# Moving the first weight loads and stores, the token-block sums and the background rows' loads

**Profile.** How to read it: one execution, slowest core, us unless ns; L and a number is a source line. 1 busy time by engine, 2 the same in 40 slices (tenths; PEclk the granted TensorE clock), 3 DMA queues, 4 the chain that set the end, 5 groups by cost and what they waited for, 6 DMA issues and landing times.

```text
span 1190.5 us, 15212 instructions
## 1 busy us (share of the span) xinstructions
PE 1149.6 (97%) x5026; PEld 919.5 (77%) x5026; DVE 738.0 (62%) x1151; ACT 680.2 (57%) x1205; POOL 134.8 (11%) x162
## 2 busy tenths in 40 slices
PE   7886999999999999999999999999999999999998
PEld 2354878787777888888878888888788888888887
DVE  0544676778777677666555566555567555667665
ACT  4633566566666656555645556555556654556655
POOL 0442240102411000101000012000101000100000
PEclk9978999999999999999999999999999999999999
DMA  9977657555455665543445434545443454344530
GB/s 375 369 234 239 215 188 285 196 181 178 168 201 203 229 232 195 187 134 130 156 180 177 170 124 142 179 178 172 146 137 127 171 197 163 128 147 146 182 115 34
DMA packets 64057, 217.50 MB, mean 183 GB/s; under 512 B 6300, under 2 KB 25116, under 8 KB 62872
## 3 DMA queue, kind: packets, MB, share of 16 engines
q1 hardware_dynamic: 60587, 205.29, 49.7%
q0 software_dynamic: 2528, 10.39, 2.6%
q10 hardware_dynamic: 865, 0.86, 0.3%
HBM read 172.08 MB, written 44.43 MB: 182 GB/s over the span
## 4 chain that ended last, share of the span: by engine, by line
PE 82%; DMA 7%; DVE 4%; ACT 3%; issue 3%; SPq 1%; POOL 0%; ACTq 0%; DVEq 0%; POOLq 0%
PE pre L1363 15%; PE pre L1364 15%; PE pre L1365 15%; PE acc L1363 11%; PE acc L1365 11%; PE acc L1364 11%; DMA up_scratch<-ups 2%; PE pre L1335 2%; DMA x_fg<-x_dram 2%; DMA b_main<-a_scratch 1%; DMA d_in<-c_scratch 1%; ACT ring L1001 1%; DVE pre L1189 1%; DVE sig L1213 1%; PE pre L1296 1%
## 5 line engine op out<-in xcount | busy, mean ns | idle before, releaser
L1363 PE MATMUL pre<-area,ups 128*128 128x512 f32 (+1 forms) x840 | 333.9, 397 | 19.5 <-DVE pre L1189 7.2
L1219 DVE TENSOR_TENSOR ring<-sig,ring 128x512 fp32r<-128x512 f32 (+1 forms) x336 | 233.7, 704 | 172.8 <-ACT ring L1001 166.4
L1364 PE MATMUL pre<-area,ups 128*128 128x512 f32 (+1 forms) x840 | 326.6, 389 | 0.0
L1365 PE MATMUL pre<-area,ups 128*128 128x512 f32 (+1 forms) x840 | 326.2, 388 | 0.0
L1001 ACT CAST ring<-sig 128x512 fp32r<-128x512 f32 (+1 forms) x336 | 205.0, 612 | 196.9 <-DVE sig L1213 196.9
L1363 PE MATMUL acc<-ring,downs 128*128 128x512 f32 (+1 forms) x672 | 260.5, 388 | 2.8 <-DVE ring L1219 2.5
L1365 PE MATMUL acc<-ring,downs 128*128 128x512 f32 (+1 forms) x672 | 259.6, 386 | 0.0
L1364 PE MATMUL acc<-ring,downs 128*128 128x512 f32 (+1 forms) x672 | 259.4, 386 | 0.0
L1363 PEld LDWEIGHTS pre<-area,ups 128*128 128x128 f32 x840 | 158.9, 189 | 66.4 <-DVE pre L1189 22.1
L1213 DVE TENSOR_TENSOR sig<-sig,pre 128x512 f32<-128x512 f32 (+1 forms) x252 | 167.1, 670 | 41.6 <-ACT sig L991 36.8
L991 ACT ACTIVATE sig<-pre 128x512 f32<-128x512 f32 (+1 forms) x252 | 146.4, 586 | 69.5 <-PE pre L1365 66.2
(11 more groups left out here) (100 smaller groups left out, 686.2 us busy)
## 6 DMA issues: line engine op xcount, KB each, us to landing
ups<-up_scratch SPq DMA_DIRECT2D x100, 896.0 KB, 4.6
downs<-down_scratch SPq DMA_DIRECT2D x70, 512.0 KB, 5.2
up_scratch<-ups SPq DMA_DIRECT2D x20, 896.0 KB, 3.6
x_fg<-x_dram SPq DMA_DIRECT2D x8, 1024.0 KB, 12.5
down_scratch<-downs SPq DMA_DIRECT2D x14, 512.0 KB, 4.1
filt_bg<-filt_dram SPq DMA_DIRECT2D x12, 512.0 KB, 6.2
ups_raw<-w_dram SPq DMA_DIRECT2D x20, 256.0 KB, 3.7
d_in<-c_scratch SPq DMA_DIRECT2D x16, 288.0 KB, 6.1
```

Of the source, the lines that this page charges most:

```text
L1219: nc.vector.tensor_tensor(low[:, 0:w], sig[:, pos, 0:w], high[:, 0:w].bitcast(F32), ALU.subtract).then_inc(split_ready, 1)
L1363: nc.tensor.matmul(dst, wh, h, start=start, stop=False, skip_group_check=onto)
L1364: nc.tensor.matmul(dst, wh, l, start=False, stop=False, skip_group_check=onto)
L1365: return nc.tensor.matmul(dst, wl, h, start=False, stop=stop, skip_group_check=onto)
```

**Timings so far.**

| What | Value |
|---|---|
| time, median of 3 runs | 1193.27 us |
| the profiled execution: its time, span of its trace | 1192.53 us, 1190.5 us |
| TensorE (PE) busy | 1149.6 us, 97% of the span |
| VectorE (DVE), ScalarE (ACT), GpSimd (POOL) busy | 738.0, 680.2, 134.8 us |
| PE busy and granted clock, 60 to 75 us | 11.51 of 15 us, 1.00 |
| the same, 75 to 90 us | 12.99 of 15 us, 0.54 |
| the same, 90 to 110 us | 11.49 of 20 us, 0.91 |
| the same, 110 to 130 us | 17.50 of 20 us, 0.83 |
| the same, 130 to 190 us | 58.90 of 60 us, 1.00 |
| the same, 500 to 800 us | 298.17 of 300 us, 1.00 |
| DMA share and rate, 75 to 90 us | 0.95, 282 GB/s |

**Reference program.**

```python
def _attn_ref(x, filt_r, filt_i):              # x: (2, 3008, 256)
    X = np.fft.rfft(x, axis=1)
    Y = X * (filt_r + 1j * filt_i)[None, :, :]
    return np.fft.irfft(Y, n=x.shape[1], axis=1)

def _moe_ref(x, w_gate, w_val, w_out):         # 6016 x 256, 256 x 1536 (twice), 1536 x 256
    return (1 / (1 + np.exp(-(x @ w_gate))) * (x @ w_val)) @ w_out

def _moe2_ref(x, w_in, w_out):                 # 256 x 2048, 2048 x 256
    h = x @ w_in
    return (h * (1 / (1 + np.exp(-1.702 * h)))) @ w_out
```

**Patch.**

1. Raw weights of steps 2 and 3 and the first raw down weights are asked for as soon as the foreground filters have been used for the last time, ahead of the last store of the transformed spectrum. The other raw down weights are asked for in steps 0 and 2.
2. The stores of built weights, the rest of batch 0's spectrum rows and the first part of batch 1's stage A rows wait until the first tokens' rows have landed (`d_loaded`); the other batch 1 rows are stored in steps 3 to 5, not 0 to 2. The second pair's stage D and casts move two steps later.
3. The sums of token blocks move from GpSimd to VectorE, between its other work; VectorE's low part of block B of a step comes after the next step's first merge.
4. Background rows (`load_b_bg`) are asked for one step sooner, background filters one step later.
5. Four filler matmuls stand before the first stage D where there were two.

```diff
 def d_place(phase, g):
-    at = g - 3 if phase == (1, 0) else g - 1
+    at = g - 5 if phase == (1, 0) else g - 1
...
 def x_cast_place(phase, g):
-        return {6: (0, 1), 8: (3, 4, 2), 10: (5, 6)}.get(g, ())
+        return {8: (0, 1), 10: (3, 4, 2), 11: (5, 6)}.get(g, ())
...
+def low_place(phase, g, late):
+    if phase[0] == 2:
+        return ({3: (0, 1), 6: (4,), 7: (6,)} if late else {6: (3,), 7: (2, 5)}).get(g, ())
+    if phase == (1, 0):
+        return ({8: (0, 1), 10: (3, 4, 2)} if late else {11: (5, 6)}).get(g, ())
+    return {4: (0, 1), 6: (3, 4), 8: (2, 5), 10: (6,)}.get(g, ()) if late else ()
+
+def sum_place(phase, g, late):
+    if phase[0] == 2:
+        return ({5: (4, 2), 6: (6,)} if late else {6: (5,)}).get(g, ())
+    if phase == (1, 0):
+        return ({10: (5, 6)} if late else {9: (4, 2)}).get(g, ())
+    return {2: (4, 2), 4: (5, 6)}.get(g, ()) if late else ()
...
         @block.sync
-            for p in range(len(C_PIECES)):
+            for p in range(len(C_PIECES) - 1):
                 store_c_early(p)
-            sp.wait_ge(c0_stored, 32 * len(C_PIECES))
-            load_d(0)
             sp.wait_ge(cross_ready, 2 * BC_CHUNKS)
             for n in range(2, UP_RING):
                 load_up(n)
             load_down(0)
-            for q in range(1, DOWN_RING - 1):
-                load_down(q)
+            store_c_early(len(C_PIECES) - 1)
+            sp.wait_ge(c0_stored, 32 * len(C_PIECES))
+            load_d(0)
+            sp.wait_ge(d_loaded, 32)
             for n in range(2):
                 store_up(n)
...
-                if phase == (1, 0) and g == 1:
+                if phase == (1, 0) and g in (0, 2):
+                    load_down(g // 2 + 1)
+                if phase == (1, 0) and g == 2:
                     sp.wait_ge(c_stored, 64)
                     load_d(2)
-                if phase == (1, 0) and g == 4:
+                if phase == (1, 0) and g == 6:
                     load_d(3)
...
-                if phase == (1, 0) and g == 10:
+                if phase == (1, 0) and g == 9:
                     sp.wait_ge(a1_stored, 96)
                     sp.wait_ge(a1_late_stored, 32)
+                    for j in (BC_CHUNKS, BC_CHUNKS + 1):
+                        load_b_bg(j)
+                if phase == (1, 0) and g == 11:
                     sp.wait_ge(x_ready, 14)
                     for j in (BC_CHUNKS, BC_CHUNKS + 1):
-                        load_b_bg(j)
                         load_filt_bg(j)
...
         @block.gpsimd
-            for n in range(2):
+            for n in range(UP_RING):
                 sums_of_w(n)
-            pool.wait_ge(c_evac, BC_CHUNKS)
+            pool.wait_ge(d_loaded, 32)
             for r in range(2):
...
-                if phase == (1, 0) and g < 3:
-                    store_a1(g)
-                if g == 3 - phase[0] and n >= SETS[1] and PHASES[PHASES.index(phase) - 1][0] == 1:
-                    sums_of_y(PHASES[PHASES.index(phase) - 1][1])
+                if phase == (1, 0) and 3 <= g < 6:
+                    store_a1(g - 3)
...
         @block.vector
+            def sum_of_blocks(s, w, i):
+                left, right = {4: (3, 2), 2: (2, 0), 5: (3, 2), 6: (1, 5)}[i]
+                return nc.vector.tensor_tensor(s[:, i, 0:w], s[:, left, 0:w], s[:, right, 0:w], ALU.subtract)
...
+                low_blocks(n, False)
+                sum_blocks(n, False)
                 merge_c(n)
+                if kind(n) == "U" and kind(n - 1) != "G":
+                    low_of_gated(n - 1, BLOCK_B)
...
                     merge_d(n)
+                    if n and kind(n - 1) != "G":
+                        low_of_gated(n - 1, BLOCK_B)
                     extras(n)
...
                     low_of_gated(n, BLOCK_C)
-                    low_of_gated(n, BLOCK_B)
+            low_of_gated(len(STEPS) - 1, BLOCK_B)
...
         @block.tensor
-            for bank in (1, 2):
+            for bank in (1, 2, 1, 2):
                 nc.tensor.matmul(pre[:, bank, :], mat_b, flat(mats[:, 0:4, :]), start=True, stop=True)
```

More of the change, by code:

```diff
@@ L771, in sums_of_w @@
                 nc.gpsimd.tensor_tensor(raw[:, 6, :], raw[:, 2, :], raw[:, 5, :], ALU.subtract).then_inc(w_sums, 1)
[L773 to L790, removed]
             def store_out(p):
@@ L816, in _ @@
             for n, (phase, g) in enumerate(STEPS):
-                if (m := up_build_place(phase, g)) is not None:
+                if (m := up_build_place(phase, g)) is not None and m >= UP_RING:
                     sums_of_w(m)
-                if phase == (1, 0) and g < 3:
-                    store_a1(g)
-                if g == 3 - phase[0] and n >= SETS[1] and PHASES[PHASES.index(phase) - 1][0] == 1:
-                    sums_of_y(PHASES[PHASES.index(phase) - 1][1])
+                if phase == (1, 0) and 3 <= g < 6:
+                    store_a1(g - 3)
                 if g == 2 and n >= SETS[1] and PHASES[PHASES.index(phase) - 1][0] == 2:
                     store_out(PHASES[PHASES.index(phase) - 1][1])
-                if d_place(phase, g - 1) is not None and d_place(phase, g - 1)[0] % 2 == 1 and d_place(phase, g - 1)[1] == 1:
-                    sums_of_x(x_target(phase))
             pool.wait_ge(out_stored, 32 * (PAIRS - 1))
@@ L1162, in low_of_x, with sum_of_x, sum_of_y @@
                                         ALU.subtract).then_inc(x_ready, 1)
+            def sum_of_blocks(s, w, i):
+                left, right = {4: (3, 2), 2: (2, 0), 5: (3, 2), 6: (1, 5)}[i]
+                return nc.vector.tensor_tensor(s[:, i, 0:w], s[:, left, 0:w], s[:, right, 0:w], ALU.subtract)
+            def sum_of_x(p, i):
+                dve.wait_ge(x_raw, 4 * (p - 1) + 4)
+                dve.wait_ge(x_sums, 4 * p + {4: 0, 2: 1, 5: 2, 6: 3}[i])
+                sum_of_blocks(xs, pair_width(p), i).then_inc(x_sums, 1)
+            def sum_of_y(p, i):
+                for t in range(2):
+                    dve.wait_ge(acc_copied[t], PHASES.index((1, p)) + 1)
+                dve.wait_ge(y_sums, 4 * p + {4: 0, 2: 1, 5: 2, 6: 3}[i])
+                sum_of_blocks(ys, pair_width(p), i).then_inc(y_sums, 1)
             def low_of_y(p, i):
@@ L1228, in extras, with low_blocks, sum_blocks @@
                     low_of_down(q)
[L1229 to L1232, removed]
+                low_blocks(n, True)
+                sum_blocks(n, True)
+            def low_blocks(n, late):
+                phase, g = STEPS[n]
+                for i in low_place(phase, g, late):
+                    if x_target(phase) is not None:
+                        low_of_x(x_target(phase), i)
+                    elif y_target(phase) is not None:
+                        low_of_y(y_target(phase), i)
+            def sum_blocks(n, late):
+                phase, g = STEPS[n]
+                for i in sum_place(phase, g, late):
+                    if x_target(phase) is not None:
+                        sum_of_x(x_target(phase), i)
+                    elif y_target(phase) is not None:
+                        sum_of_y(y_target(phase), i)
             low_of_first(0)
```

**Estimate beforehand.** From 200 us the kernel was taken as bound by matmuls, so gains lay between 66 and 120 us: 3 + 5 us from two waits and 5 from the clock, 13 us; later effects even; likeliest 1180 us, range 1171 to 1188.

**Effect.** Run time went down by 0.85%.

The changed kernel takes 1182.97 us (median of 4 runs, 1182.44 to 1184.55) against 1193.38 us before (4 runs, 1191.9 to 1194.97): a ratio of 0.9915, interval 0.9898 to 0.9932. The profiled execution took 1182.44 us; its trace spans 1180.6 us, 9.9 us less than before.

A forecast was written before the change was run, and what follows sets the result against it.

The forecast's parts named there:

- its premise: From 200 us TensorE has little idle time and is bound by matmuls; the change can win only between 66 and 120 us.
- Both waits go nearly whole, 3 + 5 us: Between 66 and 120 us, TensorE's 3.15 us wait for ScalarE and step 2's 5.6 us late copy nearly vanish.
- 5 us from the clock: First 48 row transforms take 5.1 us, not 8.20; with half-clock products of steps 0 to 2 shortened, 5 us in all.
- Perhaps 2 us from VectorE's reordering, and as much lost: Later, reordering recovers perhaps 2 of TensorE's 7.2 us merge wait; added sums and squeezed steps 8 to 11 cost as much.
- The rival: Held-back stores collide with loads of steps 2 to 5: 1197 us; chance of slower by over 0.2% was 0.06.
- The rival's other two terms: First store again 28 us under way from a later start; background filters, asked a step later, miss the first background product.

**Why the prediction was right on the time and wrong on the cause.**

Forecast were 1180 us, a range of 1171 to 1188, and faster with a chance of 0.90. The kernel took 1182.97 us, 0.9915 of the time before. The number held by luck, for a reason that the forecast had priced at nothing. What failed first was its premise: that past 200 us the kernel is bound by matmuls, so that this change could win only between 66 and 120 us. At step 12, at 197 us, the changed kernel was 0.9 us behind the old one, and the whole 10 us came after that.

**The main cause is one move in VectorE's list.** The low part of block B of a step (the low half of a split operand, on VectorE) used to come before the first merge of the next step. It waits for a ScalarE cast which ScalarE does only after other work of that next step, so the merge, on which TensorE waits, stood behind a wait that was none of its own. Moving this low part behind the merge (in gate steps behind the second one), alone, in the kernel before, took the time from 1192.18 to 1183.73 us (0.9922, interval 0.9904 to 0.994). Putting it back, alone, in the changed kernel gave 1196.22 us (1.0033 of before, interval 1.0022 to 1.0043). The mechanism shows in VectorE's waits: 166.4 us in front of that cast before, 0.2 us after the move alone; TensorE's wait for the merge fell from 7.2 to 2.2 us. The Trainium skill, "TensorE: Matmul & The Clock Gate", section "Architectural detail: the array is 16× 32×32, not 1× 128×128", says that ScalarE and VectorE work their queues strictly first in, first out; the trace agrees, with 1.61 us of VectorE idle in front of the low part and the merge only behind it.

**"Both waits go nearly whole, 3 + 5 us": half true, and worth nothing at the end.** The 3.15 us wait for the first down weights did go. The 5.6 us wait of step 2 became four waits of 6.0 us together. The forecast took it that the first store's landing held the raw weights of step 4 back, and overlooked what comes next in the same list: in SyncE's list the stores of step 2's built weights and of the first down weights stand ahead of this load, and they waited for VectorE's splits, which ended at 97.85 and 98.46 us, in a step 0 that had become later. The load was issued at 98.91 us, 1.26 us sooner than before. Already before, the last of these stores was issued at 96.03 us and SyncE then stood 3.7 us for the landing, so with the splits where they were, asking sooner could win 3.7 us of the 5 at most.

**"5 us from the clock": wrong in sign.** Asking for the raw weights ahead of the last spectrum store delayed the first tokens' rows from 66.82 to 70.08 us at issue (that store took 4.18 us to land), and keeping the stores away shortened their landing little: TensorE could start 6.30 us after issue (76.38 - 70.08), against 6.81 before (73.63 - 66.82). The longer filler ended at 74.39 us, TensorE idled 1.99 us, and the granted clock from 75 to 90 us was 0.56. The 48 transforms took 10.25 us, not the 5.1 hoped for. With the first tokens' rows asked for ahead of the raw weights again, TensorE did not idle and the transforms took 5.45 us. The price itself rested on one execution: the 8.20 us that the forecast read as half clock were so only in part, and in two other executions with the start as before the same transforms took 5.55 us, so that there was little left to win.

**Why even the sooner steps came to nothing.** The changed kernel was 7.2 us ahead at step 5. The row transforms of the second pair, 5.8 us in all (1.48 + 1.48 + 1.53 + 1.29), had moved from steps 3 to 6 into steps 5 to 8. The first two of them, 2.96 us, were thereby put off past the start of step 5, so that much of the lead was only work put off. The profile shows the rest going into raw weights that landed late for step 6 (it started 12.3 us after step 5, before 9.7), a half-clock stretch around 145 us (granted clock 0.91 from 130 to 150 us), and a wait of TensorE for rows of the second pair in step 7 (1.49 us; before, in step 5, 0.60 us). With only the new loads, stores, fillers and places, and VectorE's list as before, the kernel took 1193.84 us (1.0005, interval 0.9994 to 1.0017). With the first tokens' rows asked for ahead of the raw weights, all else as changed, step 0 started 7.9 us sooner than in the changed kernel; 1.9 us of that were left at step 12, and no difference in time that could be told from the changed kernel's (0.9925, interval 0.99 to 0.995). A lead that no change had made went the same way: with block B's low part alone moved, one execution started step 0 4.4 us sooner than before and step 12 0.7 us later. How much of this is the raw weights' landing and how much the places of the second pair's rows was not separated; what sets the start of step 12 stays open.

**"Perhaps 2 us from VectorE's reordering, and as much lost": mis-sized.** The move was worth about 10 us in the profile (10.2 us at the last step), more than all 7.2 us that the profile called a wait for the merge. A busy TensorE is not one at its peak: from 300 to 370 us the idle time was 3.6 us (70 - 66.40), yet with block B's low part moved 24 more matmuls fitted into the same window, 5.0 us at 0.21 us each (70.00 / 334). A loss from VectorE's other changes, the new sums and the shifted low parts of layer 2, did exist: 2.4 us in the old order (1196.22 against 1193.84). In the new order it does not show.

**The rival** was that the held-back stores collide with loads of steps 2 to 5, 1197 us. The collision is real: with batch 1's rows stored in steps 0 to 2, one raw load of 256 KB took 14.75 us, not 6.23, and the kernel 1186.87 us. The change put those stores into steps 3 to 5 and so kept the price down. The rival's other two terms did not come: stores of built weights between 60 and 130 us landed in 3.6 to 7.3 us, where the first had taken 28.72 us before, and VectorE waited 1.6 us in all for background filters.

**What to carry to other kernels.**

In an engine that works a fixed list in order, look at what stands directly ahead of the operation that the bottleneck engine waits for, and at what that neighbour waits for: 166 us of idle time on a VectorE that was 62% busy looked harmless, and one move of that wait behind the merge was worth 0.78%, nearly the whole 0.85% of the change. When a load is to be issued sooner, read the entries ahead of it in its queue: removing one condition only uncovers the next. And follow a lead step by step to the end before you count it; here 7 us won by step 5 were gone by step 12.

**What the runs showed of the hardware.**

- The 48 small row transforms took 5.45 us when TensorE came to them without idling and 5.55 us in two profiles after about 1.2 us of idle time, but 8.20 us after 1.25 us, and 10.25 us after 1.99 us (in three more profiles, after 1.91, 2.14 and 2.24 us, they took 8.86, 10.11 and 10.47 us). At full clock 48 would take 5.1 us by the rate of the later ones (14 in 1.48 us), so the stretch ran at about full clock, in part at half and wholly at half; nearly equal idle times (1.20 and 1.25 us) stood before different clocks.
- GpSimd and VectorE slow each other when both work on SBUF operands. In the kernel before (timeline, 311 to 337 us), the split of weights, 1.09 us elsewhere, takes twice that beside GpSimd's sums, which are stretched too (2.01 us for one that takes 1.30 us elsewhere):

```profile
313.15 1.62 POOL L777 TENSOR_TENSOR ys<-ys 128x512 f32<-128x512 f32 x1
313.55 2.17 DVE L1131 TENSOR_TENSOR ups<-ups_raw,ups 128x896 fp32r<-128x896 f32 x1
...
314.85 2.01 POOL L779 TENSOR_TENSOR ys<-ys 128x512 f32<-128x512 f32 x1
```

The Trainium skill, "GPSIMD Engine Reference", section Specifications, says that GpSimd shares its SBUF interfaces with VectorE and that they contend when VectorE reads two SBUF inputs; these rows agree. Yet taking 62.4 us of GpSimd's work away (134.8 to 72.4 us busy) was worth nothing measurable once the merges were free.
